# Recurrence and two feed-forward layers in one kernel: the scatter moved behind the next unit's first level, fold and gate products dealt evenly

## The diff under test

The fold products are dealt over 30 places, six in each of turns 1 to 5, two or three at each, instead of four at each of four places in turns 1 to 4. The gate products are dealt over all six places of turn 0, four at each, instead of eight at each of three. The copies out of PSUM stand at the places where a fold ends, and the loads of w3 stand in the turn behind the one in which their buffer's fold ends. On GpSimd the scatter of a group stands in the following turn, behind that turn's first level and ahead of its square.

```diff
--- before.py
+++ after.py
@@ -35,6 +35,7 @@
 PIECES = 24
 FIRST_GROUP = 6
 FIRST_SLOT = 2
+FOLD_SLOTS = SPLITS * (FIRST_GROUP - 1)
 E_SCALE = 1024.0
 ROW = WX + 2
 GATE, TOKEN = WX, WX + 1
@@ -288,15 +289,20 @@
 
         def gates_of(u, at):
 
-            return range(8 * (at // 2), 8 * (at // 2) + 8) if u == 0 and at % 2 else range(0)
+            return range(4 * at, 4 * at + 4) if u == 0 else range(0)
 
         def folds_of(u, at):
 
-            half = (0, None, 1, 2, None, 3)[at] if at != 1 and at != 4 else None
-            if half is None or not 1 <= u <= 4:
-                return []
-            i = 2 * (u - 1) + half // 2
-            return [(i, half % 2)]
+            n = SPLITS * (u - 1) + at
+            return range(FT * FT * n // FOLD_SLOTS, FT * FT * (n + 1) // FOLD_SLOTS) if 0 <= n < FOLD_SLOTS else range(0)
+
+        def folds_ended(u, at):
+
+            return [n // FT for n in folds_of(u, at) if n % FT == FT - 1]
+
+        def fold_turn(i):
+
+            return next(u for u in range(1, FIRST_GROUP) for at in range(SPLITS) if i in folds_ended(u, at))
 
         def piece_of(u, at):
 
@@ -418,9 +424,10 @@
             def turn(u):
                 if live(u + 3):
                     load_k(u + 3)
-                for n in (2 * u - 1, 2 * u):
-                    if W_SLOTS <= n < FT:
+                for n in range(W_SLOTS, FT):
+                    if u == fold_turn(n - W_SLOTS) + 1:
                         load_w3(n)
+                    if n in (2 * u - 1, 2 * u):
                         load_w12(n)
                 if live(u) and u:
                     load_v(u)
@@ -559,6 +566,10 @@
             def turn(u):
                 if live(u):
                     first_level(u)
+                for at in range(SPLITS):
+                    piece = piece_of(u - 1, at)
+                    if piece and piece[0] and piece[1] == RANK:
+                        scatter(piece[0] - 1)
                 if live(u + 2):
                     square(u + 2)
                 if live(u + 1):
@@ -566,10 +577,6 @@
                     beta_keys(u + 1)
                 if live(u + 2):
                     normalise(u + 2)
-                for at in range(SPLITS):
-                    piece = piece_of(u, at)
-                    if piece and piece[0] and piece[1] == RANK:
-                        scatter(piece[0] - 1)
 
             nc.gpsimd.memset(keys[:, :, D:PAD], 0.0).then_inc(q["key_pad_clear"], 1)
             nc.gpsimd.memset(state[:], 0.0).then_inc(q["state_clear"], 1)
@@ -710,9 +717,8 @@
                                      ).then_inc(q["w_upper"], 1)
 
             def dense(u, at):
-                for i, half in folds_of(u, at):
-                    if half:
-                        take_fold(i)
+                for i in folds_ended(u, at):
+                    take_fold(i)
                 for j in splits_of(u, at):
                     split_w(j)
                 piece = piece_of(u, at)
@@ -1379,15 +1384,14 @@
                                       skip_group_check=True)
                 last.then_inc(q["y_done"], 1)
 
-            def fold(i, half):
-                if half == 0:
+            def fold(i, k):
+                if k == 0:
                     pe.wait_ge(q["wgo_taken"], 1)
                     pe.wait_ge(q["w3_in"], 16 * (i + 1))
                     since(pe, q["w34_taken"], i - 1)
-                for k in range(half * FT // 2, (half + 1) * FT // 2):
-                    last = mm(psum[:, UP + i % 2, 0:WX], w3T[:, i % W_SLOTS, k, :], wo_x[:, k, :],
-                              start=(k == 0), stop=(k == FT - 1))
-                if half:
+                last = mm(psum[:, UP + i % 2, 0:WX], w3T[:, i % W_SLOTS, k, :], wo_x[:, k, :],
+                          start=(k == 0), stop=(k == FT - 1))
+                if k == FT - 1:
                     last.then_inc(q["w34_done"], 1)
 
             def logit_columns(products):
@@ -1450,8 +1454,8 @@
             def dense(u, at):
                 if gates_of(u, at):
                     logit_columns(gates_of(u, at))
-                for i, half in folds_of(u, at):
-                    fold(i, half)
+                for n in folds_of(u, at):
+                    fold(n // FT, n % FT)
                 piece = piece_of(u, at)
                 if piece:
                     c, k = piece
```

## The computation

```python
# q, k, v: (4, 8, 768, 48); beta: (4, 8, 768); x after the recurrence: (3072, 384)
def _attn_ref(q, k, v, beta):
    k_n = k / (np.linalg.norm(k, axis=-1, keepdims=True) + 1e-06)
    for t in range(S):
        kt, vt, bt = (k_n[:, :, t], v[:, :, t], beta[:, :, t, None])
        y[:, :, t] = np.einsum('bhd,bhde->bhe', q[:, :, t], state)
        v_old = np.einsum('bhde,bhd->bhe', state, kt)
        state = state + bt[:, :, :, None] * np.einsum('bhd,bhe->bhde', kt, vt - v_old)

def _moe_ref(x, w1, w2, w3, w_out):          # w1, w2: (384, 1024); w3: (1024, 1024)
    return ((x @ w1) * (x @ w2) @ w3) @ w_out

def _moe2_ref(x, modality_id, w_gate, modality_bias, w1, w2):   # 8 experts, 384 -> 1024 -> 384
    logits = x @ w_gate + modality_bias[modality_id]
    e_idx = np.argmax(logits, axis=1)
    # gate_w: the softmax of the logits at e_idx
    for e in range(E):
        mask = e_idx == e
        out[mask] = gate_w[mask, None] * (np.maximum(x[mask] @ w1[e], 0.0) @ w2[e])
```

## Baseline

| what | value |
|---|---|
| median of 3 runs | 988.99 us (986.44 to 989.28) |
| the profiled execution | 982.71 us, span of the profile 980.8 us |
| mean granted TensorE clock | 0.955 of full speed |
| TensorE busy | 889.7 us, 91% of the span |
| VectorE, ScalarE, GpSimd busy | 497.3, 343.7, 277.7 us |
| fold products L1388 | 49.4 us in 128 records, two a product |
| gate products L1397 | 10.7 us in 48 records, two a product |
| scatter L555 | 23.4 us in 24 records |

### Profiler output for the unedited kernel

One profiled execution on the slowest core, in us unless ns is written; L12 is line 12 of the kernel. 1 busy time (PEld: TensorE's weight loads), 2 busy tenths in 40 slices (PEclk: granted clock), 3 DMA queues, 4 the chain that ended last, 5 costly groups with the idle time before them and its releaser, 6 DMA issues.

```text
span 980.8 us, 29550 instructions
## 1 busy us (share of the span) xinstructions
PE 889.7 (91%) x11972; PEld 746.7 (76%) x11973; DVE 497.3 (51%) x891; ACT 343.7 (35%) x628; POOL 277.7 (28%) x296
## 2 busy tenths in 40 slices
PE   4898878999998999899989999997369999999996
PEld 3666556778876887688768878986259898989985
DVE  2456656665675567556755673232356333333332
ACT  1234343443554355435533442221153222222221
POOL 5333333444434443444344421010001101011010
PEclk9999986999999999999989999998579999999998
DMA  7333211111111111111111101100941111111110
GB/s 248 104 103 113 75 37 37 38 38 38 47 39 58 38 44 42 59 38 46 40 59 30 29 23 46 32 34 18 320 181 44 42 42 41 38 41 41 48 42 21
DMA packets 46570, 60.13 MB, mean 61 GB/s; under 512 B 9192, under 2 KB 39160, under 8 KB 45552
## 3 DMA queue, kind: packets, MB, share of 16 engines
q1 hardware_dynamic: 38640, 42.35, 14.4%
q0 software_dynamic: 3200, 9.56, 2.6%
q10 hardware_dynamic: 4608, 6.46, 2.5%
HBM read 42.26 MB, written 11.77 MB: 55 GB/s over the span
## 4 chain that ended last, share of the span: by engine, by line
PE 76%; POOL 7%; DVE 6%; issue 5%; ACT 3%; DMA 1%; SPq 1%; ACTq 0%; POOLq 0%; DVEq 0%
PE banks L1418 17%; PE banks L1543 12%; PE banks L1557 11%; PE banks L1436 10%; PE banks L1278 4%; PE banks L1388 3%; PE banks L1355 2%; PE banks L1574 2%; PE banks L1345 2%; PE banks L1367 2%; PE banks L1238 2%; POOL nm L535 1%; POOL inv L539 1%; DVE corr L873 1%; POOL sorted_rows L555 1%
## 5 line engine op out<-in xcount | busy, mean ns | idle before, releaser
L1418 PE MATMUL banks<-xr,w12r 128*128 128x512 f32 x864 | 226.4, 410 | 0.0
L1418 PEld LDWEIGHTS banks<-xr,w12r 128*128 128x128 f32 x864 | 159.9, 193 | 35.9 <-DVE xr L933 0.2
L1543 PE MATMUL banks<-experts,kept 128*128 x486 | 124.6, 411 | 11.0 <-DVE experts L1170 8.5
L1543 PEld LDWEIGHTS banks<-experts,kept 128*128 128x128 f32 x486 | 92.6, 195 | 32.3 <-issue 11.6
L1557 PE MATMUL banks<-experts,kept 128*128 x624 | 114.8, 340 | 0.0
L1436 PE MATMUL banks<-kept,hr 128*128 128x392 f32 x576 | 112.2, 347 | 0.0
L1557 PEld LDWEIGHTS banks<-experts,kept 128*128 128x128 f32 x624 | 107.1, 188 | 0.0
L1436 PEld LDWEIGHTS banks<-kept,hr 128*128 128x128 f32 x576 | 100.9, 188 | 2.0
L585 POOL DMA_INDIRECT out<-ys,xs x26 | 25.6, 984 | 259.8 <-DVE ys L1205 259.8
L523 POOL TENSOR_TENSOR kb<-keys,beta_sb 128x384 f32<-128x384 f32 x24 | 29.1, 1214 | 245.5 <-PE banks L1377 245.5
L621 ACT ACTIVATE inv<-banks 128x512 f16<-128x512 f32 x96 | 57.2, 596 | 84.9 <-PE banks L1278 72.4
(11 more groups left out here) (144 smaller groups left out, 1338.9 us busy)
## 6 DMA issues: line engine op xcount, KB each, us to landing
raw<-in_moe_w SPq DMA_DIRECT2D x6, 1536.0 KB, 7.3
kq<-in_qT SPq DMA_DIRECT2D x24, 256.0 KB, 2.7
xs<-sorted_rows ACTq DMA_DIRECT2D x28, 197.0 KB, 2.4
kraw<-in_k SPq DMA_DIRECT2D x24, 192.0 KB, 2.3
vals<-in_v SPq DMA_DIRECT2D x48, 96.0 KB, 2.5
w3T<-in_w3T SPq DMA_DIRECT2D x8, 512.0 KB, 4.4
w<-in_w SPq DMA_DIRECT2D x8, 384.0 KB, 4.7
xT<-yT SPq DMA_DIRECT2D x48, 64.0 KB, 2.1
```

The costliest lines, as they stand in the source:

```text
L1418: last = mm(psum[:, UP + w, :], w12r[:, p, w, k, j * P:(j + 1) * P], xr[:, r, k, :], start=(k == 0 and p == r), stop=(k == KT - 1 and p == 1))
L1543: last = mm(psum[:, f, :], xsr[:, w, p, k, :], experts[:, bass.ds(slot * (2 * WE) + at, FF // 2)], start=(k == 0 and p == r), stop=(k == K ...
```

## Forecast, written ahead of the run

Up to about 700 us one chain of small steps over all engines, TensorE in fixed order, sets the time; 11 us less, 4 more for the scatter and 1 more for clock dips give 6 us less, 983 us, range 974 to 990.

## On the chip

Change in run time: -0.68%.

The kernel with the change took 980.97 us (median of 4 runs, 980.64 to 981.22) against 987.72 us before (4 runs, 986.05 to 989.28). The ratio is 0.9932, with a 95% interval of 0.9911 to 0.9953: 6.75 us less.

The account below looks back on a forecast made before the run.

Parts of the forecast that it names:

- Gates: Turn 0: products dealt four to a place, 1.75 us each instead of 3.51 on the chain; about 3 us saved.
- Folds in turns 1 to 4: With two or three fold products a place, each of turns 1 to 4 loses about 1.2 us, 5 in all.
- Turns 5 and 6: Turn 5 takes nine us of folds into idle time, keeps the clock; with the start of turn 6, 3 us less.
- Scatter: Three turns with scatter and live attention: the wait only moves, TensorE's next piece runs slowly; 1.3 us each, 4 us more.
- One us for more clock dips where folds are thin: Where thinner folds leave gaps, extra dips of the clock cost 1 us more.

## Afterwards

### Why the prediction was right, and which terms were mis-sized

The main cause of the measured 6.75 us is the new dealing of gate and fold products: over more places, and a fifth of the folds into turn 5. Alone it made the kernel 11.7 us faster (974.66 against 986.39 us). The move of the scatter took part of that back: alone it made the kernel slower, 993.08 against 986.39 us, by 6.7 us timed and by 4.8 us in the three turns where it acts. The prediction had 11 us less, 4 us more and 1 us more, 983 us in all; measured were 980.97 us.

- Gates, forecast 3 us less in turn 0: 23.01 us became 19.76 us, 3.25 us less. The step holds: with four products a place, half of the last piece before the scores is gone, and the piece at place 4 fills a wait for VectorE.
- Folds in turns 1 to 4, forecast 1.2 us a turn, 5 in all: measured 8.3 us (96.4 us of turns became 88.2). This term was mis-sized. The forecast 1.2 us is about what the piece before the scores lost when two of its four products left it (2.85 us became 1.51). That part held: with all 16 products of a turn kept and dealt evenly over the same four turns, these took 91.9 us, 4.5 us less than before (and the whole kernel 985.33 us). What was not counted is that three products a turn leave for turn 5. TensorE was busy for 20.96 of 23 us there, and a fold product is 0.71 us (2.85 us for four), 2.1 us for three; taking them out made turns 1 to 3 another 1.6 to 1.7 us shorter each and turn 4 1.1 us longer, 3.7 us in all. In turn 1 up to a us of this is uncertain, for three traces with the old dealing have 23.66 to 24.59 us for it.
- Turns 5 and 6, forecast 3 us less: measured 0.1 us (47.71 became 47.57). The clock was kept as forecast until the eighth fold, whose w3 tile was asked for only when turn 5 had begun; TensorE stood for 2.3 us and fell to its lower clock. With that tile asked for one turn earlier, turns 5 and 6 took 44.23 us, 3.5 us less than before, and the kernel 976.92 us. So the mechanism was right, and a load that the change had put too late hid it. The prediction hadn't looked at when that load is issued.
- Scatter, forecast 1.3 us on each of three turns, 4 in all: measured 2.5, 1.6 and 0.7 us, 4.8 in all, and 1.5 us for the last against a second trace of the kernel before. The argument holds in each step. GpSimd's scatter, first level and square come to the same sum in either order; VectorE's program waits for the square ahead of the mask that the second pair needs; the wait went from the first pair (2.99 us) to the second (4.68 us); and the slow nine matmuls (4.21 us), which had run while others waited, are on the path. With the square ahead of the scatter this wait is gone and the kernel takes 968.96 us. The Trainium skill, "PSUM — Partial Sum Buffer", in the section "Engine vs sequencer instructions", calls the queues of ScalarE, VectorE and GpSimd "strict FIFO"; the trace agrees, since the mask stood behind sums of squares that it doesn't use, for 6.03 us.
- One us for more clock dips where folds are thin: turns 1 to 3 had none, their granted clock is 1.00. Turn 4 had more, and it stands in the 8.3 us above: its wait before the first pair grew from 2.45 to 4.51 us, its granted clock fell from 0.94 to 0.87, and it became only 0.4 us shorter, where turns 1 to 3 gave 2.3 to 3.2 us. VectorE's one-time work on the modality ids stands ahead of what this pair needs; it began 4.2 us behind the scores and not 3.3, and lasted 5.5 us and not 4.9. That it began late because a fold now ends at the start of this turn, whose copy VectorE waits for, is read from the order of its instructions and not shown by a run. The dip of turn 5 stands behind the late tile.

The two folds terms erred in opposite ways, 3.3 us too little and 2.9 us too much, which is why a sum of 11 us came out as 11.6 us. That the total lies so near the forecast is in this part luck.

### What to carry to other kernels

Moving a long piece to a later place on an in-order engine helps only if what still stands behind it isn't awaited soon by the same chain. Add up the engine's work up to each consumer before and after; here the sum up to the square was unchanged, and putting the scatter one instruction later was worth 12 us. Where an engine is over 90% busy in a stretch and idle for a third of a later one, moving work into the later one pays most of its length (1.6 of 2.1 us a turn here), and then the loads of that work have to be asked for in time for it. And one trace can be the odd one: if it differs from its own timed runs by as much as the change does, take another before reading a difference from it.

### What the runs showed of the hardware

While GpSimd issues the four indirect DMAs of a scatter (about 5 us), VectorE and ScalarE can stop altogether, with a releaser that the profile calls remote, which names no instruction of this core. In the second trace of the kernel before this happened in each of turns 12, 16 and 20, and in turn 24 (who waited, for what: us in total, times, longest):

```profile
DVE rest L908 <- remote: 14.2, 3, 5.1
...
ACT inv L633 <- remote: 11.0, 3, 3.8
...
ACT inv L627 <- remote: 5.3, 1, 5.3
```

The first trace of the same kernel has none of them, and is 4.5 us shorter in its span. In turns 12, 16 and 20 the stop costs the kernel before nothing, for its turns wait for GpSimd anyway (27.3 to 27.5 us with it, 27.3 to 28.1 us in the trace without it). With the scatter behind the square it is on the path: TensorE waits 1.5 to 1.7 us for VectorE behind it in each of these turns, a part of why they took 25.1 to 26.7 us, where turns without a scatter take 22.7 to 24.4 us. The traces of the four kernels with the scatter right behind the first level have it in turn 24 alone, where ScalarE waited 6.7 to 6.8 us; in turns 12, 16 and 20 their VectorE waits for the square meanwhile. With the new dealing and the scatter at its old place it is in all four turns again. Of the 16 stops in all traces, 14 ended 0.8 to 1.2 us behind the last of the scatter's four DMAs; that points to the scatter and doesn't say how it holds the engines. What holds the engines, the scatter's descriptors, a semaphore's update that comes late, or a block of program that isn't there yet, wasn't settled. The Trainium skill, "Runtime: NRT & Kernel Launch", in the section "Instruction fetch mechanics", says that each engine fetches its program in blocks over a DMA queue of its own, mostly hidden. In one stop that fetch isn't what was late: with the scatter behind the square, VectorE began nothing in turn 16 for 4.24 us up to 393.79 us, and the last block before that, by the DMA records of the trace, was fetched from 384.65 us on in 0.95 us. For the other stops it stays open.

TensorE's clock fell to the lower of its two levels (1.2 and not 2.4 GHz) behind waits of 2.3 to 4.7 us. Behind the wait of 4.68 us in turn 12 nine matmuls took 4.21 us instead of 2.33, and behind that of 2.29 us for the late tile in turn 5, after two matmuls of the fold at full speed, 32 small ones took 1.06 us instead of 0.69. It came back with the next dense piece or the one behind it. Turn 5 without folds had a mean granted clock of 0.61, and with them and no late tile 1.00.
